# Spreading gate values over the partitions: TensorE transposes of equal-valued rows in place of a ones matrix times a diagonal

### What does this kernel compute?

```python
x = attn_out.transpose(0, 2, 1, 3).reshape(B * S, H * D)      # 3072 x 384, from the attention stage
# stage 2, _moe_ref: 8 experts, the best one for each active token, weighted by its gate
do_compute = x @ w_skip > 0
logits = xc @ w_gate                                          # xc = x[do_compute]
probs = exp(logits - logits.max(-1)) / (sum(exp(...)) + 1e-09)
gate_w = probs[arange, argmax(logits)]
y[mask] = gate_w[mask, None] * (relu(xc[mask] @ w1[e]) @ w2[e])   # for each expert e
out[do_compute] = xc + y
# stage 3, _moe2_ref
h = x @ w_in
return (h * sigmoid(h)) @ w_out                               # 384 -> 2048 -> 384
```

### What was edited?

The tile `diag` [112, 2, 112] becomes `wide` [112, 2, 128]. VectorE fills a row of it with 128 equal numbers (ones times the row's gate) instead of scaling the rows of the identity. TensorE transposes `wide` half by half instead of multiplying ones by `diag`. Both leave the same [128, 224] in `pG`. The semaphore `diag_done` is renamed `wide_done`; its waits are the same.

```diff
-        diag = sb("diag", [SUB, 2, SUB])
+        wide = sb("wide", [SUB, 2, 128])
...
             def gate(P, e):
-                pe.wait_ge(P["diag_done"], P.n(E, e + 1))
+                pe.wait_ge(P["wide_done"], P.n(E, e + 1))
                 for k in range(2):
-                    mm = pe.matmul(pG[:, k * SUB:(k + 1) * SUB], routing.ones[0:SUB, :], diag[:, k, :],
-                                   start=True, stop=True)
+                    mm = pe.transpose(pG[:, k * SUB:(k + 1) * SUB], wide[:, k, :], ident[0:SUB, 0:SUB])
                 mm.then_inc(P["gB_done"], 1)
...
                 for k in range(2):
-                    x = dve.tensor_scalar(diag[:, k, :], ident[0:SUB, 0:SUB], sm[:, k:k + 1], None, ALU.mult)
-                x.then_inc(P["diag_done"], 1)
+                    x = dve.tensor_scalar(wide[:, k, :], routing.ones[0:SUB, :], sm[:, k:k + 1], None, ALU.mult)
+                x.then_inc(P["wide_done"], 1)
```

More of the change, by code:

```diff
@@ L1203, in __init__ @@
     def __init__(self, sem, prefix, own="", r=0):
-        self.s = {n: sem(prefix + n) for n in ("""xt_in0 xt_in1 turned ex_done gate_step diag_done gB_done gB_out xT_out
+        self.s = {n: sem(prefix + n) for n in ("""xt_in0 xt_in1 turned ex_done gate_step wide_done gB_done gB_out xT_out
             up_done h_out down_done y_read kept idle_act ids_moved """ + own).split()}
@@ L1571, in gates @@
                 if e > 0:
-                    dve.wait_ge(P["diag_done"], P.n(E, e))
+                    dve.wait_ge(P["wide_done"], P.n(E, e))
                 dve.tensor_reduce(sm[:, :], ex[:, :, :], AX.X, ALU.add).then_inc(P["gate_step"], 1)
```

### Where does the old version spend its time?

One profiled execution on the slowest core, in us unless ns is written; L12 is line 12 of the kernel. 1 busy time (PEld: TensorE's weight loads), 2 busy tenths in 40 slices (PEclk: granted clock), 3 DMA queues, 4 the chain that ended last, 5 costly groups with the idle time before them and its releaser, 6 DMA issues.

```text
span 856.1 us, 13210 instructions
## 1 busy us (share of the span) xinstructions
PE 834.7 (98%) x5190; PEld 745.4 (87%) x5190; DVE 361.0 (42%) x674; ACT 343.4 (40%) x636; POOL 158.6 (19%) x196
## 2 busy tenths in 40 slices
PE   8899999999998799999999999999999999999997
PEld 6578888888897699999998998999999999999997
DVE  1588888889686223333222122132132132132112
ACT  6888988898643121111113222222222222222221
POOL 3101222622405025455100001001001001001001
PEclk9999999999999999999999999999999999999999
DMA  9999698576533778988610001001001001000001
GB/s 170 156 189 265 87 140 123 109 107 85 133 139 128 189 191 253 213 228 245 219 8 1 1 0 38 1 1 38 1 1 37 1 1 38 1 1 37 1 1 39
DMA packets 174998, 77.33 MB, mean 90 GB/s; under 512 B 152424, under 2 KB 168136, under 8 KB 174928
## 3 DMA queue, kind: packets, MB, share of 16 engines
q1 hardware_dynamic: 170000, 60.55, 35.1%
q0 software_dynamic: 4928, 15.84, 6.6%
HBM read 60.81 MB, written 15.59 MB: 89 GB/s over the span
## 4 chain that ended last, share of the span: by engine, by line
PE 88%; DMA 3%; ACT 3%; issue 3%; DVE 1%; POOL 1%; SPq 1%; POOLq 0%; DVEq 0%; ACTq 0%
PE f_pU L1753 23%; PE f_pO L1759 23%; PE e_pY L1466 9%; PE e_pH L1452 7%; PE sc L549 5%; PE kvp L563 4%; PE yp L581 3%; PE yp L583 2%; PE sc L599 2%; PE tq L531 2%; PE tk L536 2%; PE cs L506 2%; DMA idle<-xs 2%; PE cs L519 1%; PE cs L520 1%
## 5 line engine op out<-in xcount | busy, mean ns | idle before, releaser
L1753 PE MATMUL f_pU<-f_xT,wi 128*128 128x512 f32 x864 | 215.1, 395 | 0.8 <-DVE f_xT L1694 0.8
L1759 PE MATMUL f_pO<-wo,gT 128*128 128x384 f32 x1152 | 213.8, 336 | 0.0
L1759 PEld LDWEIGHTS f_pO<-wo,gT 128*128 128x128 f32 x1152 | 202.6, 188 | 7.5
L1753 PEld LDWEIGHTS f_pU<-f_xT,wi 128*128 128x128 f32 x864 | 161.3, 188 | 32.5 <-DVE f_xT L1694 1.2
L1710 DVE TENSOR_TENSOR gT<-g,gT 128x512 fp32r<-128x512 f32 x96 | 66.5, 692 | 286.5 <-ACT gT L1737 286.5
L1732 ACT ACTIVATE g<-f_pU 128x512 f32<-128x512 f32 x96 | 57.5, 599 | 298.3 <-PE f_pU L1753 298.3
L1700 POOL DMA_INDIRECT out<-o,row_of x24 | 24.1, 1004 | 419.1 <-DVE o L1721 412.7
L1452 PE MATMUL e_pH<-e_xT,ring 128*128 128x224 f32 x384 | 74.3, 353 | 1.8 <-DVE e_xT L1589 1.0
L1452 PEld LDWEIGHTS e_pH<-e_xT,ring 128*128 128x128 f32 x384 | 72.5, 190 | 2.3 <-issue 1.2
L1466 PE MATMUL e_pY<-hT,ring 128*128 128x224 f32 x384 | 74.1, 353 | 0.0
L1466 PEld LDWEIGHTS e_pY<-hT,ring 128*128 128x128 f32 x384 | 72.1, 190 | 0.2 <-ACT store L1541 0.2
(11 more groups left out here) (180 smaller groups left out, 981.4 us busy)
## 6 DMA issues: line engine op xcount, KB each, us to landing
ring<-in_moe_w SPq DMA_DIRECT2D x16, 1536.0 KB, 10.2
ring<-in_a_re SPq DMA_DIRECT2D x8, 576.0 KB, 8.6
ring<-in_a_im SPq DMA_DIRECT2D x8, 576.0 KB, 8.7
ring<-in_q SPq DMA_DIRECT2D x8, 576.0 KB, 7.8
ring<-in_k SPq DMA_DIRECT2D x8, 576.0 KB, 8.5
vraw<-in_v SPq DMA_DIRECT2D x8, 576.0 KB, 6.5
xs<-zero SPq DMA_DIRECT2D x9, 343.9 KB, 8.9
part<-in_moe_w_in POOLq DMA_DIRECT2D x12, 256.0 KB, 6.6
```

The source lines that it names most:

```text
L1753: mm = pe.matmul(pU[f % 2][:, :], wi[:, pw, c, f * 128:(f + 1) * 128], xT[b % 2][:, px, c, :], start=(k == 1), stop=(k == NK * len(TERMS)))
L1759: mm = pe.matmul(pO[t][:, 0:DM], gT[f % GB][:, pg, t * 128:(t + 1) * 128], wo[:, pw, f, :], start=(f == 0 and k == 0), stop=(f == NF - 1 a ...
```

### How fast was the old version?

| | |
|---|---|
| median of 3 runs | 858.09 us (857.64 to 858.4) |
| profiled execution, its own time | 857.83 us |
| its span | 856.1 us |
| TensorE matmul busy | 834.7 us (98%) |
| VectorE, ScalarE, GpSimd busy | 361.0, 343.4, 158.6 us |
| share of the chain that ended last on TensorE | 88% |
| e_pH L1452 busy (up), 384 records | 74.3 us |
| e_pY L1466 busy (down), 384 records | 74.1 us |

### Did it help?

The edit hardly moved the run time (-0.23%).

| | before | changed |
|---|---|---|
| median, 11 executions each on one chip | 858.71 us (857.5 to 860.51) | 856.8 us (856.15 to 857.72) |
| ratio of changed to before | | 0.9977, 95% interval 0.9969 to 0.9984 |
| profiled execution, its span | 857.83, 856.1 us | 857.72, 856.0 us |
| TensorE matmul records | 5190 | 5174 |

The changed kernel is faster by 0.23%, with 0.16% to 0.31% inside the interval. The two profiled executions show only 0.1 us between their spans. The profiled execution of the changed kernel is the slowest of its eleven, so its span has to be taken apart before it says anything about the gates.

The account below looks back on a forecast made before the run. TensorE alone was taken to bound the expert stage once the idle tokens land. Six gates at 0.26 us save 1.5 us; 858.1 less 1.5 was given as 856.5 us, 8 times in 10 between 855.8 and 857.5.

Parts of the forecast that it names:

- The mechanism: Each gate on TensorE: four records, 0.45 us, become two transposes, 0.19 us; 0.26 us per gate removed from the path.
- The sum: Expert stage: six of eight gates are on the chain, 6 x 0.26 = 1.5 us saved.
- The dense stage: Behind the expert stage: it only starts earlier and keeps its length.
- The first two gates: Experts 0 and 1: their 0.5 us is hidden, as TensorE then waits for the idle tokens until 303.2 us.
- VectorE: Rows for the gates grow from 112 to 128 numbers, but are made an expert ahead, off the path.
- The size of the outcome: Whole kernel: 856.5 us, gain 0.18%; chances 0.4 faster by over 0.2%, 0.56 within 0.2%, 0.04 slower.
- The rival: Behind first gate: weights start up to 0.3 us earlier, idle tokens land 2 us later, ending near 858.6 us; no separate chance.

### Why was the prediction right, and where it was not?

**The mechanism.** I predicted that a gate is four TensorE records with products and two with transposes, 0.45 us and 0.19 us, and that this lies in full on the path. Both held. When the transposes alone were turned back into ordinary products, with the new tile and operands kept, the gate went back to four records and 0.45 us, and the time to that of the kernel before (ratio 1.0002, interval 0.9993 to 1.0011). The main cause of the gain is therefore that TensorE made this fp32 transpose in one record where it made a product of the same operands in two. Multiplied by nine, the pair cost 0.193 us as transposes and 0.447 us as products, each over 48 added pairs.

**The sum.** I took six gates on the path at 0.26 us each and wrote 1.5 us (6 x 0.26 is 1.56). From the first second-layer product of the expert stage to the end, a stretch that holds just those six gates, the rest of the expert stage and the dense stage, four profiles with products in these gates measured 549.7 to 549.9 us, and eight with transposes 548.2 to 548.3 us. That is 1.6 us, so all else in the stretch kept its length to 0.1 us. The dense stage kept its own, as forecast: 406.1 us from its first copy on the chain of waits (449.96 us before, 449.86 us changed) to the end.

**The first two gates.** I said that the exchange at experts 0 and 1, 0.5 us together, is hidden because TensorE then waits until the idle tokens land. For the execution that I had before me this holds: TensorE waited 0.25 us there, and work cut ahead of such a wait only lengthens it. As a rule for all executions it failed. The landing moved over some 6 us from one profile to another, and in ten of fourteen TensorE did not wait for it at all. There the gate of expert 0 counted for 0.22 us (19.96 us from the first copy of the transposed tokens to the first second-layer product with products, 19.74 us with transposes). The gate of expert 1 counted for nothing, but for another reason than the one I gave: TensorE waits 0.28 us for VectorE's copy of the next tokens right after it. Where the tokens landed late, both were hidden as I said; with transposes for these two gates alone, TensorE waited 1.27 us for the tokens and the stretch took 21.0 us. By these stretches the change is worth 1.6 us in an execution with a late landing and 1.8 us in the others.

**VectorE.** I put VectorE's wider rows off the path, an expert ahead. That holds behind expert 0, where the chain of waits has no VectorE until the end of the stage. At expert 0 they are on it, as the chain of waits through that gate shows (0.48 us for the wider pair of rows, 0.46 us for the narrower); the term is 0.02 us, so it did not matter.

**The size of the outcome.** I gave 856.5 us and a gain of 0.18%; the first comparison measured 856.8 us and 0.23% (0.16% to 0.31%). I had started from 858.1 us, and the kernel before took 858.7 us in that comparison. Two more comparisons of the same kernels gave ratios of 0.9989 (0.9980 to 0.9998) and 0.9985 (0.9976 to 0.9994). The 33 executions of the changed kernel in the three have a median of 857.04 us and those of the kernel before 858.44 us (65, without a single one that took 1406 us), so 1.4 us or 0.16%; drawn again at random within each comparison, the difference lies between 1.1 and 1.8 us in 95% of the draws. I had given 0.4 to a gain over 0.2% and 0.56 to one within 0.2%. The first comparison fell on the one side of that line and the two later ones on the other, and all three intervals contain it: which side the first would show was luck.

**The rival.** The way to the other side was that the expert weights, issued behind the first gate, would start earlier and delay the idle tokens. No run shows that. The earliest issue of those weights in any profile, at 297.98 us, goes with the earliest landing, and none of the three profiles of the changed kernel waits for the landing at all. That these loads never delay each other is not shown by this, only that it is not what the change brought.

### What carries over to other kernels?

An fp32 product with an identity, or of ones with a diagonal, gives what a transpose can give: count its records in the trace and try the transpose (of equal-valued rows, for the diagonal). Here it left half the records, and 0.19 us for 0.45 us; other sizes and types were not tried. Price it by its steps in the chain of waits, not by the mean time of one record, and count only the places where TensorE is not about to wait for something else. When a change is worth a microsecond and the whole run scatters by two, cut the trace at a point behind the scatter and compare the stretches: here the later stretch agreed within 0.2 us among all profiles of either kind and gave 1.6 us, while 11 executions of each kernel gave an interval 1.3 us wide.

### What did the runs show that I had not expected?

- Two profiled spans of nearly equal length (856.1 and 856.0 us) hid a gain of 1.65 us in the later part, since the first second-layer product started 1.55 us later (307.80 in place of 306.25 us). Behind that is a stretch at a granted clock of 0.59 from 288 to 292 us, ahead of the first gate of that launch; what brought it is open.
- An early arrival can be followed by a slower clock. With one wait moved, TensorE reached the idle tiles sooner, waited 1.69 us for them and then ran at a granted clock of 0.50 for 2 us; six transposes took 1.38 us in place of 0.77 us. Another kernel waited 1.27 us in the same place and kept the full clock.
- The idle tokens, loaded by the same eight transfers each time, landed anywhere from about 298.5 to 304.7 us (GpSimd's first issue behind them, at 299.13 to 305.40 us, less the 0.65 us between landing and issue in the kernel before). This spread is several times what the whole change is worth, so whether something is hidden behind such a landing cannot be read from one trace.
- Fillers can outlast the wait that they are meant to fill. Three more before the expert stage took 1.9 us at the full clock, where the wait was 1.64 us, and in four profiles they pushed the first tokens 0.1 to 1.5 us back, the more the later they started.
